# First product of the second feed-forward as seven block products

**Profiler page.** How to read it: one execution, slowest core, us unless ns; L and a number is a source line. 1 busy time by engine, 2 the same in 40 slices (tenths; PEclk the granted TensorE clock), 3 DMA queues, 4 the chain that set the end, 5 groups by cost and what they waited for, 6 DMA issues and landing times.

```text
span 779.8 us, 11316 instructions
## 1 busy us (share of the span) xinstructions
PE 768.6 (99%) x4018; PEld 666.2 (85%) x4018; DVE 501.3 (64%) x778; ACT 491.1 (63%) x940; POOL 286.7 (37%) x315
## 2 busy tenths in 40 slices
PE   7999999999999999999999999999999999999998
PEld 7899999999989888888888888888888888888886
DVE  5898898898887999999887979965111111121111
ACT  5788888888998888887666767775222222222222
POOL 3346556555575532222212222237322212222221
PEclk9999999999999999999999999999999999999999
DMA  7487586676341631000000021143000100010001
GB/s 179 96 194 167 136 198 153 145 175 143 94 116 32 193 98 55 1 1 1 1 1 0 28 82 54 34 130 108 1 1 0 55 1 0 1 55 0 1 1 54
DMA packets 66503, 54.27 MB, mean 70 GB/s; under 512 B 30704, under 2 KB 54800, under 8 KB 66448
## 3 DMA queue, kind: packets, MB, share of 16 engines
q1 hardware_dynamic: 66304, 53.52, 26.6%
q10 hardware_dynamic: 144, 0.03, 0.0%
HBM read 29.40 MB, written 3.19 MB: 42 GB/s over the span
## 4 chain that ended last, share of the span: by engine, by line
PE 91%; DVE 3%; ACT 3%; DMA 1%; issue 1%; POOL 1%; SPq 0%; ACTq 0%; POOLq 0%; DVEq 0%
PE y_ps L1273 33%; PE h_ps L1252 32%; PE s_ps L1170 7%; PE pt_ps L1181 7%; PE pv_ps L1204 7%; PE pr_ps L1132 1%; PE pr_ps L1102 1%; ACT pt_hi L656 1%; PE pr_ps L1101 1%; DVE pt_lo L950 1%; PE pr_ps L1122 1%; ACT probs L649 1%; DMA w_raw<-in_moe_w_out_dram 1%; DMA raw_qk<-in_k_dram 0%; DVE nmax L937 0%
## 5 line engine op out<-in xcount | busy, mean ns | idle before, releaser
L597 POOL TENSOR_TENSOR g_lo<-f_t,g_hi 128x512 fp32r<-128x512 f32 x96 | 125.0, 1303 | 366.8 <-ACT g_hi L734 366.8
L1065 DVE TENSOR_TENSOR f_t<-h_ps,f_a 128x512 f32<-128x512 f32 x48 | 33.2, 691 | 203.4 <-ACT f_a L826 203.4
L1252 PE MATMUL h_ps<-x_lo,w_hi 128*128 128x512 f32 x384 | 149.4, 389 | 0.0
L1252 PE MATMUL h_ps<-x_hi,w_lo 128*128 128x512 f32 x384 | 149.4, 389 | 0.0
L1252 PE MATMUL h_ps<-x_hi,w_hi 128*128 128x512 f32 x384 | 149.4, 389 | 0.0
L734 ACT ACTIVATE g_hi<-f_t 128x512 fp32r<-128x512 f32 x96 | 60.8, 633 | 137.5 <-PE y_ps L1273 120.5
L950 DVE TENSOR_TENSOR pt_lo<-pt_ps,pt_hi 128x384 fp32r<-128x384 f32 x192 | 97.9, 551 | 23.1 <-ACT pt_hi L656 21.7
L656 ACT ACTIVATE pt_hi<-pt_ps 128x384 fp32r<-128x384 f32 x192 | 83.6, 488 | 24.8 <-PE pt_ps L1181 24.5
L937 DVE TENSOR_REDUCE nmax<-s_ps 128x1 f32<-128x768 f32 x96 | 90.5, 943 | 1.9 <-PE s_ps L1170 1.7
L649 ACT ACTIVATE probs<-s_ps,nmax 128x768 f32<-128x768 f32 x96 | 86.9, 905 | 3.5 <-DVE nmax L937 3.5
L1252 PEld LDWEIGHTS h_ps<-x_lo,w_hi 128*128 128x128 f32 x384 | 72.1, 188 | 15.1
(11 more groups left out here) (146 smaller groups left out, 1478.0 us busy)
## 6 DMA issues: line engine op xcount, KB each, us to landing
w_raw<-in_moe_w_in_dram SPq DMA_DIRECT2D x32, 256.0 KB, 3.0
w_raw<-in_moe_w_out_dram SPq DMA_DIRECT2D x32, 256.0 KB, 3.5
ka<-qk_b SPq DMA_DIRECT2D x31, 192.0 KB, 3.7
raw_qk<-in_q_dram SPq DMA_DIRECT2D x16, 192.0 KB, 4.1
raw_qk<-in_k_dram SPq DMA_DIRECT2D x16, 192.0 KB, 4.9
qa<-qk_lo SPq DMA_DIRECT2D x16, 192.0 KB, 3.9
qk_b<-qk_lo SPq DMA_DIRECT2D x16, 192.0 KB, 4.0
raw_v<-in_v_dram SPq DMA_DIRECT2D x16, 192.0 KB, 2.7
```

Source lines behind the costliest of these rows:

```text
L597: pool.tensor_tensor(g_lo[n % 2][:, :], f_t[n % 2][:, :], g_hi[n % 2][:, :].bitcast(F32), ALU.subtract).then_inc(g_lo_done, 1)
L1065: dve.tensor_tensor(f_t[n % 2][:, :], h_ps[n % 4][:, :], f_a[n % 2][:, :], ALU.subtract).then_inc(g_done, 1)
L1252: last = pe.matmul(h_ps[n % 4][:, :], w[f][:, ws], x[:, cols], start=(kt == 0 and i == 0), stop=(kt == KT - 1 and i == 2))
```

**Timings so far.**

| what | value |
|---|---|
| time, median of 3 runs | 782.2 us (780.9 to 782.44) |
| span of the profiled execution | 779.8 us |
| PE busy | 768.6 us (99%) |
| PEld busy | 666.2 us (85%) |
| DVE, ACT, POOL busy | 501.3 (64%), 491.1 (63%), 286.7 us (37%) |
| granted clock of TensorE | 9 tenths or more in all 40 slices |
| chain that ended last, PE's share | 91% |
| of it y_ps L1273 and h_ps L1252 | 33% and 32% |
| in 420 to 500 us: DVE, ACT, POOL busy | 69.14, 59.24, 19.47 of 80.00 us |
| in 600 to 680 us: DVE, ACT, POOL busy | 11.73, 19.54, 19.43 of 80.00 us |

**Task.**

```python
def _moe_ref(x, w_in, w_out, a, b):          # first feed-forward
    h = x @ w_in                              # x (1536, 512), w_in (512, 2048)
    P = a[0] + a[1] * h + a[2] * h**2 + a[3] * h**3
    Q = 1.0 + abs(b[0]) * abs(h) + abs(b[1]) * h**2
    return (P / (Q + 1e-06)) @ w_out          # w_out (2048, 512)

def _moe2_ref(x, w_in, w_out):                # second feed-forward
    h = x @ w_in
    g = h - np.tanh(h)
    return g @ w_out

x = attention(q, k, v, centroids)             # 2 x 8 heads, 768 tokens, width 64,
...                                           # masked to equal clusters
x = _moe_ref(x, ...)
return _moe2_ref(x, ...)
```

**Patch.** The first product of the second feed-forward, x @ w_in, is made by Strassen's scheme in its form with seven products and fifteen sums. Two stages of 768 tokens take the place of three blocks of 512. A stage has 8 steps; a step makes the hidden chunks q and q + 8. Its 2 x 2 blocks are token halves of 384, halves of 256 of the inner dimension, and the two hidden chunks. GpSimd makes the sums of tokens (once a stage) and of weights (once a step); ScalarE and VectorE copy and add the products. `w_in` and `w_out` of the second layer are streamed anew in each stage through three and two buffers. tanh, the subtraction and the split of g go over 768 columns. The second product has six banks of 128 tokens and 36 matmuls of 512 columns a step. The memory of the first feed-forward is used again as its chunks come free.

```diff
+        P5, P1, P3, P6, P7, P2, P4 = range(1, 8)
+        Z_BANK, Y_BANK = h_ps[0], h_ps[1]
+        OUT_BANK = [h_ps[2], h_ps[3]] + y_ps
+
+        def made(e, product):
+            return 7 * e + product
+
+
+        POOL_S_AT = {37: (0, 1), 38: (2, 3), 39: (4, 5), 40: (6,), 41: (7, 8), 42: (9, 10), 43: (11,)}
+        POOL_SUMS_AT = {40: 0, 43: 1, 46: 2}
+        S_HI_AT = {39: 0, 40: 1, 41: 2, 42: 3}
+        WQ_HI_AT, WO_HI_AT = {43: 0, 45: 1}, {46: 0}
+        WQ_LO_AT, WO_LO_AT = {44: 0, 46: 1}, {47: 0}
+        STEP_S_AT = {1: (0, 1, 2), 2: (3, 4, 5), 3: (6, 7), 4: (8, 9), 5: (10, 11)}
+        STEP_S_HI_AT = {2: (0,), 3: (1, 2), 4: (3,)}
@@ sync engine: weights streamed, one load of two chunks per step
+            def load_wq(e):
+
+                q = e % QUADS
+                if e >= WQ_BUFS:
+                    sp.wait_ge(prod_done, made(e - WQ_BUFS, P4))
+                raw = wq_raw[e % WQ_BUFS]
+                for i, f in enumerate((q + QUADS, q)):
+                    sp.dma_start(raw[:, i * DM:(i + 1) * DM].rearrange("p (t f) -> p t f", t=KT),
+                                 w_in_v[1][:, :, f * P:(f + 1) * P]).then_inc(wq_in[e % WQ_BUFS], 16)
+            for e in range(STEPS):
+                if e + 4 < STEPS:
+                    load_wq(e + 4)
+                if e + 2 < STEPS:
+                    load_wo(e + 2)
@@ GpSimd: one token_sums call is one operation on 768 columns
+            def token_sums(stage, i):
+
+                a11, a12, a21, a22 = [[x_block(x, stage, half, kt).bitcast(F32) for x in (x_hi, x_lo)]
+                                      for half, kt in ((0, 0), (0, 2), (1, 0), (1, 2))]
+                t0, t1 = block_a(tok_sum[0][:, :]), block_a(tok_sum[1][:, :])
+                s1, s2, s3, s4 = [s_raw[stage][:, k, :] for k in range(4)]
+                if i == 0:
+                    pool.wait_ge(x2_lo_done, KT * (2 if stage == 0 else NB))
+                    link(pool.tensor_tensor(t0, a21[0], a21[1], ALU.add))
...
+                elif i == 7:
+                    pool.tensor_tensor(s4, tok_sum[0][:, :], s2, ALU.subtract).then_inc(s_raw_done, 1)
+                    pool.wait_ge(s_raw_done, 4 * stage + 4)
+                else:
+                    k = i - 8
+                    pool.wait_ge(s_hi_done, 4 * stage + k + 1)
+                    pool.tensor_tensor(s_lo[stage][:, k, :], s_raw[stage][:, k, :], s_hi[stage][:, k, :].bitcast(F32),
+                                       ALU.subtract).then_inc(s_lo_done, 1)
+
+            def weight_sums(e):
+
+                raw = wq_raw[e % WQ_BUFS]
+                b12, b22, b11, b21, t1, t2_, t3, t4 = [raw[:, k * KQ:(k + 1) * KQ] for k in range(8)]
+                pool.wait_ge(wq_in[e % WQ_BUFS], 32 * (e // WQ_BUFS + 1))
+                link(pool.tensor_tensor(t1, b12, b11, ALU.subtract))
+                link(pool.tensor_tensor(t2_, b22, t1, ALU.subtract))
+                pool.tensor_tensor(t3, b22, b12, ALU.subtract).then_inc(wq_sums, 1)
+                pool.tensor_tensor(t4, b21, t2_, ALU.subtract).then_inc(wq_sums, 1)
+
+            def g2_low(e, i):
+
+                pool.wait_ge(g2_hi_done, 2 * e + i + 1)
+                pool.tensor_tensor(g2_lo[e % 2][i][:, :], t2[i][:, :], g2_hi[e % 2][i][:, :].bitcast(F32),
+                                   ALU.subtract).then_inc(g2_lo_done, 1)
+
...
+            g2_low(0, 0)
+            for e in range(STEPS):
+                g2_low(e, 1)
+                if e + 3 < STEPS:
+                    weight_sums(e + 3)
+                for i in STEP_S_AT.get(e, ()):
+                    token_sums(1, i)
+                if e + 1 < STEPS:
+                    g2_low(e + 1, 0)
@@ ScalarE
+            def wq_high(e):
+                act.wait_ge(wq_sums, 2 * (e + 1))
+                b = e % WQ_BUFS
+                act.activation(wq_hi[b][:, :], wq_raw[b][:, KQ:8 * KQ], ACT.Copy).then_inc(wq_hi_done, 1)
...
+            def copy_p5(e):
+                act.wait_ge(prod_done, made(e, P5))
+                act.activation(p5_sb[:, :], Z_BANK[:, 0:HALF], ACT.Copy).then_inc(copy_done, 1)
...
+            def copy_u2(e):
+                act.wait_ge(prod_done, made(e, P6))
+                act.activation(u2_sb[:, :], Y_BANK[:, 0:HALF], ACT.Copy).then_inc(copy_done, 1)
...
+            def tanh2(e, i):
+                act.wait_ge(add_done, added(e, ADD_C11 if i else ADD_C22))
+                if i:
+                    act.wait_ge(copy_done, copied(e, COPY_C21))
+                if e > 0:
+                    act.wait_ge(g2_lo_done, 2 * (e - 1) + i + 1)
+                act.activation(t2[i][:, :], h2[i][:, :], ACT.Tanh).then_inc(tanh2_done, 1)
+
+            def g2_high(e, i):
+                act.wait_ge(g2_done, 2 * e + i + 1)
+                if e >= 2:
+                    wait_step(act, e - 2)
+                act.activation(g2_hi[e % 2][i][:, :], t2[i][:, :], ACT.Copy).then_inc(g2_hi_done, 1)
...
+            copy_p5(0)
+            copy_p1(0)
+            g_high(N1 - 1)
+            copy_u2(0)
+            tanh2(0, 0)
+            x2_high(NB - 1, (0, 1))
+            g2_high(0, 0)
+            x2_high(NB - 1, (2, 3))
+            copy_c21(0)
+            tanh2(0, 1)
+            for e in range(STEPS):
+                stage, q = divmod(e, QUADS)
+                ends, later = q == QUADS - 1, e + 1 < STEPS
+                g2_high(e, 1)
+                if stage > 0 and q == 0:
+                    copy_out(stage - 1, 4)
+                if later:
+                    copy_p5(e + 1)
+                    copy_p1(e + 1)
+                    copy_u2(e + 1)
+                if e + 2 < STEPS:
+                    wq_high(e + 2)
+                if later:
+                    tanh2(e + 1, 0)
+                    wo_high(e + 1)
+                    g2_high(e + 1, 0)
+                for k in STEP_S_HI_AT.get(e, ()):
+                    sums_high(1, k)
+                if later:
+                    copy_c21(e + 1)
+                if ends:
+                    copy_out(stage, 0)
+                if later:
+                    tanh2(e + 1, 1)
+                if ends:
+                    copy_out(stage, 2)
+            copy_out(1, 4)
@@ VectorE
+            def wq_low(e):
+                b, cols = e % WQ_BUFS, slice(KQ, 8 * KQ)
+                dve.wait_ge(wq_hi_done, e + 1)
+                dve.tensor_tensor(wq_lo[b][:, cols], wq_raw[b][:, cols], wq_hi[b][:, :].bitcast(F32),
+                                  ALU.subtract).then_inc(wq_lo_done, 1)
+
+            def wo_low(e):
+                b = e % WO_BUFS
+                dve.wait_ge(wo_hi_done, e + 1)
+                dve.tensor_tensor(wo_lo[b][:, :], wo_raw[b][:, :], wo_hi[b][:, :].bitcast(F32),
+                                  ALU.subtract).then_inc(wo_lo_done, 1)
...
+            def add_c12(e):
+                dve.wait_ge(prod_done, made(e, P3))
+                dve.wait_ge(copy_done, copied(e, COPY_U2))
+                dve.tensor_tensor(h2[0][:, 0:HALF], Z_BANK[:, 0:HALF], u2_sb[:, :], ALU.add).then_inc(add_done, 1)
+
+            def add_c22(e):
+                dve.wait_ge(prod_done, made(e, P7))
+                dve.tensor_tensor(h2[0][:, HALF:S], Y_BANK[:, 0:HALF], p5_sb[:, :], ALU.add).then_inc(add_done, 1)
+
+            def add_c11(e):
+                dve.wait_ge(prod_done, made(e, P2))
+                dve.tensor_tensor(h2[1][:, 0:HALF], Z_BANK[:, 0:HALF], p1_sb[:, :], ALU.add).then_inc(add_done, 1)
+
+            def g2_of(e, i):
+                dve.wait_ge(tanh2_done, 2 * e + i + 1)
+                dve.tensor_tensor(t2[i][:, :], h2[i][:, :], t2[i][:, :], ALU.subtract).then_inc(g2_done, 1)
...
+            add_c12(0)
+            add_c22(0)
+            add_c11(0)
+            g2_of(0, 0)
+            x2_low(NB - 1)
+            g2_of(0, 1)
+            for e in range(STEPS):
+                stage, q = divmod(e, QUADS)
+                ends, later = q == QUADS - 1, e + 1 < STEPS
+                if stage > 0 and q == 0:
+                    copy_out(stage - 1, 5)
+                if later:
+                    add_c12(e + 1)
+                    add_c22(e + 1)
+                    g2_of(e + 1, 0)
+                    add_c11(e + 1)
+                if e + 2 < STEPS:
+                    wq_low(e + 2)
+                if later:
+                    wo_low(e + 1)
+                if ends:
+                    copy_out(stage, 1)
+                if later:
+                    g2_of(e + 1, 1)
+                if ends:
+                    copy_out(stage, 3)
+            copy_out(1, 5)
@@ TensorE
+            def product(e, which, bank, start, weight, x_of):
+
+                b = e % WQ_BUFS
+                for j in range(2):
+                    hi = wq_hi[b][:, (weight - 1) * KQ + j * P:(weight - 1) * KQ + (j + 1) * P]
+                    lo = wq_lo[b][:, weight * KQ + j * P:weight * KQ + (j + 1) * P]
+                    for i, (w, part) in enumerate(((hi, 0), (lo, 0), (hi, 1))):
```

(228 more changed lines are left out.)

158 lines of the change are left out of this document (79 added, 79 removed).

**Effect.** Slower: a run takes 1.4% more time than it did.

| | before | after |
|---|---|---|
| time, median of four runs each | 781.99 us (780.9 to 782.44) | 792.49 us (791.28 to 793.41) |
| ratio, 95% interval | | 1.0137 (1.0122 to 1.0151) |
| span of the profiled execution | 779.8 us | 791.3 us |

The account below looks back on a forecast made before the run. TensorE was taken to bound the kernel where the change acts. The terms summed as 782.2 - 14.3 + 2 + 3.5 = 773.4 us; the prediction was 773.5 us, between 767 and 781, with chance 0.83 for faster by over 0.2%.

Parts of the forecast that it names:

- The arithmetic gain: TensorE, second feed-forward's first product: 576 matmuls of 512 columns removed (130.6 us), 672 of 384 added (116.3 us), gaining 14.3 us.
- The switch between the layers: First feed-forward's end: new splits beside GpSimd's sums backlog VectorE 5 to 10 us, mostly hidden by lead; 3.5 us charged.
- The steps: Second feed-forward: added work should hide; about 0.3 us charged in some steps during second-stage token sums, 2 us together.
- the forecast copy on ScalarE: First product's copy queues behind rounding g's second half, which waits for VectorE's 1,792-column weight split, 2.1 to 4.8 us.
- The way to the other side: Every step stalls on the copy as GpSimd slows splits: 1 us in 14 steps, 5 at switch, 787 us; slower 0.11.

**Why the prediction was wrong: what GpSimd's sums cost VectorE.**

The main cause of the 10.5 us is that the token sums which the change puts on GpSimd slow VectorE's operations with two SBUF inputs to a third of their speed (0.75 to 2.27 us) while VectorE is the fullest engine behind TensorE. With the token sums of both stages left out, and everything else of the change kept (a DMA fills their place), the kernel took 773.81 us against 792.49 with them and 781.99 before. A move of the first stage's sums to VectorE itself gave 791.47 us. Idle time below is what a group of TensorE's matmuls takes beyond 0.173 us for each of 384 columns and 0.2267 for each of 512, where that is over 0.15 us.

Point by point:

- **The arithmetic gain, right.** The forecast took 576 matmuls of 512 columns away at 0.2267 us and put 672 of 384 in at 0.173, a gain of 14.3 us. In the changed kernel the six matmuls of one product start at 599.70, 599.87, 600.05, 600.22, 600.39 and 600.57 us, and what follows at 600.74:

```profile
600.57 0.33 PE L1567 MATMUL h_ps<-x_lo,wq_hi 128*128 128x384 f32 x1
600.74 0.39 PE L1632 MATMUL h_ps<-wo_hi,g_hi 128*128 128x512 f32 x1
```

  (600.74 - 599.70) / 6 = 0.173 us. The weight load in each, 0.19 us long, did not set the pace: the matmuls started closer together than that.

- **The switch between the layers, the step that failed.** This is the stretch from 432 to 544 us, in which the first feed-forward ends and the sums and splits for the second run beside it. The forecast said: 5 to 10 us of backlog on VectorE, most of it hidden by the three units of lead, 3.5 us charged. Measured were 15.6 us of idle time on TensorE and 0.8 us of slower matmuls. The forecast counted VectorE's new operations and let "GpSimd's sums beside them" stretch only these. It had read that a split takes 1.22 us alone and up to 2.77 us beside GpSimd, and did not apply this to the polynomial of the first feed-forward, which has to run at the same time: the medians of two of its lines went from 0.75 and 0.69 us to 2.27 and 2.22. At 86% busy (69.14 of 80 us) VectorE has about 0.7 us to spare in a unit of 5.44 (5.44 x 10.86 / 80); two such operations in a unit cost it 3 us. The first slow one starts at 462.1 us and the first wait of TensorE ends at 484.6, four units later; then the lead was gone, and the units made TensorE wait by up to 3.6 us. On this point the Trainium skill agrees: "GPSIMD Engine Reference", section "Specifications", says that GpSimd's SBUF interfaces are shared with VectorE, with contention for VectorE instructions that have two SBUF inputs. The traces here show it for `f_a` and `f_bc`, and do not show it for the operations that read a bank: `f_t` by L1264 at 483.77 us ran beside a GpSimd operation (483.28 to 484.58) and took 0.75 us.

- **The steps, right in part, too small in size.** The forecast charged 2 us for steps in which the token sums of stage 1 run, by way of a copy on ScalarE that stands behind VectorE. There were 3.9 us of idle time, all before 643 us. TensorE's waits from 548 to 645 us name the forecast copy on ScalarE four times, 1.6 us together. A fifth, of 0.8 us, was not forecast: it was for GpSimd's own `g_lo`, which at 588.88 us came directly behind two token sums of 2.6 and 3.5 us. The rest of the 3.9 us has no named wait. In VectorE's timeline of a step with token sums beside it:

```profile
565.82 1.85 DVE L1332 TENSOR_TENSOR t<-h,t 128x768 f32<-128x768 f32 x1 [0.91 <-ACT t L1031]
...
568.06 3.21 DVE L1238 TENSOR_TENSOR wq_lo<-wq_raw,wq_hi 128x1792 fp32r<-128x1792 f32 x1
571.19 2.86 DVE L1244 TENSOR_TENSOR wo_lo<-wo_raw,wo_hi 128x1024 fp32r<-128x1024 f32 x1
```

  With the sums gone `t` is 0.95 us and `wq_lo` 2.02 at the median, `wo_lo` stays at 2.88, and the idle time is zero.

- **A term left out.** From 544 us on the groups take 3.8 us more than their counts at the old rates. Six matmuls of 512 columns take 1.39 us between products of 384, so 0.2317 each and not 0.2267, as the changed kernel's chain shows:

```profile
603.33 2.76 PE y_ps L1632 x12
606.10 2.10 PE h_ps L1567 x12
608.20 1.39 PE h_ps L1632 x6
```

  Why they are slower was not tried, and the cause stays open. The token sums are not the main one: a steady step behind 700 us takes 15.64 us with them and without them, where the counts at the old rates give 15.43, and over all the steps about 3.3 of the 3.8 us stay.

- **The way to the other side.** The forecast named a stall of 1 us in each of 14 steps with 5 us at the switch, 787 us, and gave slower 0.11. Slower it was, but the proportions were the reverse: the steps without token sums run free (102.00 of 102 us busy from 658 to 760 us), and the switch carried the loss. The time lies 11.5 us over the range.

That the three new splits on VectorE add to the loss is shown too: with them cut to a sixteenth and GpSimd untouched, the kernel took 787.73 us and the idle time at the switch fell from 15.6 to 11.0 us. With the sums gone and the splits kept it fell to 2.25 us, so most of what the splits cost depends on the lead having been used up by the sums. With the token sums, the weight sums and the splits all gone at the switch (the token sums of the second stage kept), 0.49 us stayed and the kernel took 776.45 us. That leaves at most 1.8 us (2.25 - 0.49) to the splits and the weight sums when the token sums are gone. One reservation holds for these numbers: where sums were left out, DMAs filled their place, and a first pair of such runs (785.65 and 781.06 us) waited for that DMA; the numbers used here are of runs in which it was issued two units earlier.

In the spans the forecast's sum is a change of -8.8 us (-14.3 + 2 + 3.5), and measured was +11.5. Of the 20.3 us between them the switch explains 12.9 (16.4 against 3.5) and the steps 5.7 (3.9 + 3.8 against 2), and 1.6 us lay before 432 us, where the change does nothing.

**What to carry to other kernels.**

Work that is moved to an idle engine is free only if it does not slow the engine that is nearly full: for GpSimd, look for VectorE operations with two SBUF inputs beside it, and multiply all of them, the old ones first, by what one row shows for such a pair. Then set the sum against the spare time of a unit and the units of lead, since a lead is spent once and every unit behind it is paid in full. If an idle time must be filled so, put the work where VectorE has slack; here the same sums, in the steps of the second layer, cost 3.9 us and at the switch 13.3.

**What the runs showed of the hardware.**

The slow form goes by GpSimd's instruction more than by VectorE's size. Beside GpSimd operations of 768 columns (1.83 to 2.2 us) an operation of 512 columns on VectorE took 2.2 us in place of 0.75; beside those of 256 columns (1.07 us) it took 1.1 us; and a VectorE operation of 112 columns took 1.88 us beside a GpSimd operation of 768 columns (505.46 to 507.30 us), and 0.46 us where it met only the last 0.33 us of one. GpSimd pays too: 256 columns took 0.73 us with VectorE quiet and 1.07 us beside it. VectorE's rows beside weight sums of 256 columns:

```profile
486.97 1.10 DVE L1280 SCALAR_TENSOR_TENSOR f_bc<-f_a,f_bc 128x512 f32<-128x512 f32 x1
488.11 1.11 DVE L1282 SCALAR_TENSOR_TENSOR f_t<-f_t,coef,f_bc 128x512 f32<-128x512 f32 x1
```

The waits cost TensorE its clock as well. Behind the longest one, of 3.63 us, the granted clock was 0.72 over six microseconds, and the first eight matmuls of 512 columns started 0.42 us apart or more, the lower level (1.2 of 2.4 GHz), before the rest went at 0.23. That group of twelve took 1.7 us more than usual, which is part of the idle time counted above. Without the token sums the longest wait was under 1 us and the granted clock 1.00 in the same stretch. The length of the wait alone does not decide it: with VectorE's splits cut, a wait of 1.85 us was followed by a granted clock of 0.72 (490 to 496 us), while in the changed kernel one of 1.9 us in nearly the same place was followed by 1.00 (492 to 498 us). Window and timeline of the changed kernel:

```profile
516.00:522.00 6.00, 5.88 (x20) 4.76 (x21) 5.41 (x8) 5.97 (x9) 1.36 (x2) 0.72 0.01 1
```

```profile
517.14 0.63 PE L1554 MATMUL y_ps<-g_lo,w_hi 128*128 128x512 f32 x1
517.57 0.63 PE L1554 MATMUL y_ps<-g_hi,w_hi 128*128 128x512 f32 x1
...
519.84 0.39 PE L1554 MATMUL y_ps<-g_hi,w_hi 128*128 128x512 f32 x1
520.07 0.40 PE L1554 MATMUL y_ps<-g_hi,w_lo 128*128 128x512 f32 x1
```
